# Key and query grams of a delta-rule kernel as four 64x64 quarters

### What does this kernel compute?

```python
k_n = k / (np.linalg.norm(k, axis=-1, keepdims=True) + 1e-06)
for t in range(S):
    kt, vt, bt = (k_n[:, :, t], v[:, :, t], beta[:, :, t, None])
    y[:, :, t] = np.einsum('bhd,bhde->bhe', q[:, :, t], state)
    v_old = np.einsum('bhde,bhd->bhe', state, kt)
    state = state + bt[:, :, :, None] * np.einsum('bhd,bhe->bhde', kt, vt - v_old)
...
h = x @ w_in
g = np.where(h > 0.0, h, alpha * (np.exp(np.minimum(h, 0.0)) - 1.0))
x = g @ w_out
...
h = x @ w_in
g = h * (1.0 / (1.0 + np.exp(-1.702 * h)))
return g @ w_out
```

### What does the change do?

A pair's gram was, for each row half, one product of 128 keys with 256 columns (keys, queries). It becomes three products on 64x64 tiles: the first 64 keys with columns 64 to 255 (192 columns, output partitions 0 to 63), the second 64 keys with the second halves of keys and queries (128 columns, output partitions 64 to 127), and the first keys with themselves (64 columns), whose result is written to output partitions 64 to 127, columns 0 to 63. The quarter of the second keys with the first queries is not formed (the mask zeroes it). `source` reads the first two diagonal blocks from partitions 64 to 127. `clear` has three steps: copy the block of sub-blocks 0 and 1 to partitions 0 to 31, zero it where it came from, zero the diagonal block of sub-block 2. In the first block the full product stays, and the first keys' own 64-column product is added over it. The mask is built for the new places, with two more memsets on GpSimd.

```diff
-CONSTS_POOL, CONSTS_DVE = 11, 3
+CONSTS_POOL, CONSTS_DVE = 13, 3
+CLEARS = 3
...
+def own_block(n):
+    rows, cols = SUB * n + HALF * (n < SUBS // 2), SUB * n
+    return slice(rows, rows + SUB), slice(cols, cols + SUB)
...
+            nc.gpsimd.memset(mask[0:HALF, 0, 0:HALF], 0.0).then_inc(consts_pool, 1)
+            nc.gpsimd.memset(mask[0:HALF, 0, HALF:P], 1.0).then_inc(consts_pool, 1)
...
-                    nc.scalar.mul(g_src[rows, :, heads], gq[rows, heads, 0, rows].rearrange("p h i -> p i h"),
+                    nc.scalar.mul(g_src[rows, :, heads], gq[own_block(sub)[0], heads, 0, own_block(sub)[1]].rearrange("p h i -> p i h"),
                                   -1.0).then_inc(g_src_ready, 1)
...
-                    nc.scalar.copy(gq[rows, :, 0, rows],
-                                   zero[rows, :].unsqueeze(2).to_broadcast([SUB, HEADS, SUB])).then_inc(diag_cleared, 1)
+                    if i == 0:
+                        nc.scalar.copy(gq[first, :, 0, second], gq[third, :, 0, second]).then_inc(diag_cleared, 1)
+                    else:
+                        act.wait_ge(diag_cleared, it * CLEARS + 1)
+                        nc.scalar.copy(gq[third, :, 0, second if i == 1 else third],
+                                       zero[third, :].unsqueeze(2).to_broadcast([SUB, HEADS, SUB])).then_inc(diag_cleared, 1)
...
             def gram_pair(i, it):
...
-                    for half in range(2):
-                        rows = slice(HALF * half, HALF * half + HALF)
-                        last = nc.tensor.matmul(banks[half][:, a * 2 * P:(a + 1) * 2 * P], kq_t[rows, p, 0, :],
-                                                kq_t[rows, p, :, :].rearrange("p a t -> p (a t)"), start=True, stop=True)
-                        if a == 1:
-                            last.then_inc(slot_filled, 1)
+                    for part in ("first", "second", "own"):
+                        for half in range(2):
+                            rows, ps = slice(HALF * half, HALF * half + HALF), banks[half][:, a * 2 * P:(a + 1) * 2 * P]
+                            flat = kq_t[rows, p, :, :].rearrange("p a t -> p (a t)")
+                            if part == "first":
+                                nc.tensor.matmul(ps[0:HALF, HALF:2 * P], kq_t[rows, p, 0, 0:HALF], flat[:, HALF:2 * P],
+                                                 start=True, stop=True)
+                            if part == "second":
+                                nc.tensor.matmul(ps[HALF:P, :].rearrange("p (a t) -> p a t", a=2)[:, :, HALF:P],
+                                                 kq_t[rows, p, 0, HALF:P], kq_t[rows, p, :, HALF:P], start=True, stop=True)
+                            if part == "own":
+                                last = nc.tensor.matmul(ps[HALF:P, 0:HALF], kq_t[rows, p, 0, 0:HALF], flat[:, 0:HALF],
+                                                        start=True, stop=True)
+                                if a == 1:
+                                    last.then_inc(slot_filled, 1)
...
             def first_gram(stage, i):
...
+                        if q == 0:
+                            last = nc.tensor.matmul(banks[half][HALF:P, a * P:a * P + HALF], kq_t[rows, p, 0, 0:HALF],
+                                                    kq_t[rows, p, 0, 0:HALF], start=True, stop=True)
...
-                    pe.wait_ge(diag_cleared, (it + 1) * SUBS)
+                    pe.wait_ge(diag_cleared, (it + 1) * CLEARS)
```

More of the change, by code:

```diff
@@ L87, in make_schedule @@
     at[FC] = [("resid", b) for b in range(RESID_BEFORE + 1, B)]
-    for n in range(SUBS):
+    for n in range(CLEARS):
         at[8 + n].append(("clear", n))
@@ L123, in make_first_block @@
     read = keys + [("source", (n, part)) for part in range(2) for n in range(SUBS)]
-    read += [("lanes", n) for n in range(3)] + [("clear", n) for n in range(SUBS)]
+    read += [("lanes", n) for n in range(3)] + [("clear", n) for n in range(CLEARS)]
     read += [("columns", r) for r in column_groups(23)] + [("inverse", 0)] + [("place", n) for n in range(SUBS)]
@@ L490, in _ @@
                                     pattern=[[1, P]], channel_multiplier=-1).then_inc(consts_pool, 1)
-            nc.gpsimd.affine_select(out=mask[:, 0, :], in_=mask[:, 0, :], compare_op=ALU.is_gt, fill=0.0, base=0,
-                                    pattern=[[-1, P]], channel_multiplier=1).then_inc(consts_pool, 1)
             nc.gpsimd.affine_select(out=mask[:, 1, :], in_=mask[:, 1, :], compare_op=ALU.is_gt, fill=0.0, base=0,
                                     pattern=[[1, P]], channel_multiplier=-1).then_inc(consts_pool, 1)
-            by_block = mask[:, 0, :].rearrange("p (i j) -> p i j", j=SUB)
+            by_block = mask[:, 0, :].rearrange("p (a i j) -> p a i j", a=2, j=SUB)
+            nc.gpsimd.affine_select(out=by_block, in_=by_block, compare_op=ALU.is_gt, fill=0.0, base=-HALF,
+                                    pattern=[[0, 2], [-SUB, 2], [-1, SUB]], channel_multiplier=1).then_inc(consts_pool, 1)
             pool.wait_ge(consts_pool, 6)
-            nc.gpsimd.affine_select(out=by_block, in_=by_block, compare_op=ALU.is_gt, fill=0.0, base=SUB,
-                                    pattern=[[SUB, SUBS], [0, SUB]], channel_multiplier=-1).then_inc(consts_pool, 1)
+            nc.gpsimd.affine_select(out=by_block, in_=by_block, compare_op=ALU.is_gt, fill=0.0, base=HALF + SUB,
+                                    pattern=[[0, 2], [SUB, 2], [0, SUB]], channel_multiplier=-1).then_inc(consts_pool, 1)
             pool.wait_ge(consts_pool, 7)
-            nc.gpsimd.affine_select(out=by_block, in_=by_block, compare_op=ALU.is_gt, fill=1.0, base=1,
-                                    pattern=[[-SUB, SUBS], [0, SUB]], channel_multiplier=1).then_inc(consts_pool, 1)
+            nc.gpsimd.affine_select(out=by_block, in_=by_block, compare_op=ALU.is_gt, fill=1.0, base=1 - HALF,
+                                    pattern=[[0, 2], [-SUB, 2], [0, SUB]], channel_multiplier=1).then_inc(consts_pool, 1)
+            pool.wait_ge(consts_pool, 8)
+            nc.gpsimd.memset(mask[0:HALF, 0, 0:HALF], 0.0).then_inc(consts_pool, 1)
+            nc.gpsimd.memset(mask[0:HALF, 0, HALF:P], 1.0).then_inc(consts_pool, 1)
             nc.gpsimd.memset(kq_t[:], 0.0).then_inc(consts_pool, 1)
@@ L548, in attention @@
                     emptied(act, *(("gram", 8 * part + 7) if it else ("gramK", 3)), it)
-                    nc.scalar.mul(g_src[rows, :, heads], gq[rows, heads, 0, rows].rearrange("p h i -> p i h"),
+                    nc.scalar.mul(g_src[rows, :, heads], gq[own_block(sub)[0], heads, 0, own_block(sub)[1]].rearrange("p h i -> p i h"),
                                   -1.0).then_inc(g_src_ready, 1)
                 if stage == "clear":
-                    rows = slice(SUB * i, SUB * i + SUB)
+                    first, second, third = (slice(SUB * n, SUB * n + SUB) for n in range(SUBS - 1))
                     act.wait_ge(g_src_ready, sources_before(it + 1))
-                    nc.scalar.copy(gq[rows, :, 0, rows],
-                                   zero[rows, :].unsqueeze(2).to_broadcast([SUB, HEADS, SUB])).then_inc(diag_cleared, 1)
+                    if i == 0:
[4 more added lines that the diff above has]
+                                       zero[third, :].unsqueeze(2).to_broadcast([SUB, HEADS, SUB])).then_inc(diag_cleared, 1)
                 if stage == "place":
@@ L640, in _ @@
                 attention(stage, i, 0)
-                if (stage, i) == ("clear", SUBS - 1):
+                if (stage, i) == ("clear", CLEARS - 1):
                     squares(1)
@@ L703, in attention @@
                     emptied(dve, "gramK", 7, it)
-                    nc.vector.tensor_scalar_mul(g_src[rows, :, half], gq[rows, half, 0, rows].rearrange("p h i -> p i h"),
+                    nc.vector.tensor_scalar_mul(g_src[rows, :, half], gq[own_block(i[0])[0], half, 0, own_block(i[0])[1]].rearrange("p h i -> p i h"),
                                                 -1.0).then_inc(g_src_ready, 1)
```

### Where does the old version spend its time?

The page is one execution under the profiler, slowest core; times in us unless marked ns, Lnnn a source line. Parts: engine busy times, 40 slices in busy tenths (PEclk is TensorE's granted clock), DMA queues, the critical chain, the costliest instruction groups (busy, mean ns, idle before and its releaser), DMA issues.

```text
span 1044.7 us, 21867 instructions
## 1 busy us (share of the span) xinstructions
PE 995.3 (95%) x8922; PEld 798.1 (76%) x8922; DVE 670.9 (64%) x1584; ACT 454.2 (43%) x678; POOL 75.0 (7%) x40
## 2 busy tenths in 40 slices
PE   5488899899999999999999999999999999999998
PEld 4375677668688878778878778888868887888887
DVE  7966699545678754668753669854559764454433
ACT  5143664553364543355443355353345354332422
POOL 5022101351000020000020000020000000000000
PEclk9689999999999999999999999999999999999999
DMA  8008586667766654867554856565757565477663
GB/s 243 0 11 236 180 263 221 227 203 199 237 180 169 189 159 125 243 165 191 169 161 135 229 165 192 168 173 138 194 155 191 156 188 159 130 226 196 189 194 102
DMA packets 79554, 184.06 MB, mean 176 GB/s; under 512 B 9056, under 2 KB 26464, under 8 KB 79456
## 3 DMA queue, kind: packets, MB, share of 16 engines
q1 hardware_dynamic: 79456, 182.68, 60.5%
HBM read 152.76 MB, written 29.88 MB: 175 GB/s over the span
## 4 chain that ended last, share of the span: by engine, by line
PE 86%; DVE 8%; ACT 3%; issue 2%; POOL 1%; DMA 0%; ACTq 0%; SPq 0%; DVEq 0%
PE y_ps L1069 35%; PE h_ps L1053 35%; PE slot L905 4%; PE slot L1013 3%; PE slot L967 2%; PE slot L982 1%; PE slot L992 1%; PE y_ps L893 1%; POOL w_hl L515 1%; DVE lanes L738 1%; DVE g_sb L814 1%; PE slot L958 1%; DVE inv_lane L744 1%; DVE gq L695 1%; PE slot L1023 1%
## 5 line engine op out<-in xcount | busy, mean ns | idle before, releaser
L1053 PE MATMUL h_ps<-x_hi,w_hl 128*128 128x512 f32 x1152 | 361.0, 397 | 12.9 <-POOL w_hl L515 7.1
L1069 PE MATMUL y_ps<-g_hi,w_hl 128*128 128x512 f32 x1152 | 366.0, 399 | 0.0
L1053 PEld LDWEIGHTS h_ps<-x_hi,w_hl 128*128 128x128 f32 x1152 | 211.4, 188 | 68.8 <-POOL w_hl L515 9.8
L606 ACT CAST g_hi<-g_sb 128x512 fp32r<-128x512 f32 x192 | 119.2, 621 | 316.4 <-DVE g_sb L814 160.2
L1069 PEld LDWEIGHTS y_ps<-g_hi,w_hl 128*128 128x128 f32 x1152 | 210.5, 188 | 50.1 <-issue 6.0
L1069 PE MATMUL y_ps<-g_lo,w_hl 128*128 128x512 f32 x576 | 225.4, 391 | 0.0
L1053 PE MATMUL h_ps<-x_lo,w_hl 128*128 128x512 f32 x576 | 222.0, 392 | 0.0
L828 DVE TENSOR_TENSOR g_lo<-g_sb,g_hi 128x512 fp32r<-128x512 f32 x192 | 132.8, 692 | 84.8 <-ACT g_hi L606 84.0
L819 DVE TENSOR_TENSOR g_sb<-h_ps,e_sb 128x512 f32<-128x512 f32 x96 | 66.2, 690 | 105.3 <-ACT e_sb L601 103.9
L1069 PEld LDWEIGHTS y_ps<-g_lo,w_hl 128*128 128x128 f32 x576 | 108.2, 188 | 24.0
L1053 PEld LDWEIGHTS h_ps<-x_lo,w_hl 128*128 128x128 f32 x576 | 108.2, 188 | 23.3
(11 more groups left out here) (109 smaller groups left out, 772.7 us busy)
## 6 DMA issues: line engine op xcount, KB each, us to landing
w_hl<-w_parts SPq DMA_DIRECT2D x320, 384.0 KB, 3.4
w_parts<-w_hl SPq DMA_DIRECT2D x32, 768.0 KB, 4.5
w_raw<-w_in SPq DMA_DIRECT2D x32, 192.0 KB, 4.4
w_raw<-w_out SPq DMA_DIRECT2D x32, 192.0 KB, 4.4
k_sb<-k_tok SPq DMA_DIRECT2D x6, 768.0 KB, 6.1
kq_t<-q_t SPq DMA_DIRECT2D x12, 384.0 KB, 6.3
v_sb<-v_tok SPq DMA_DIRECT2D x6, 768.0 KB, 7.7
y_out<-out_sb SPq DMA_DIRECT2D x18, 256.0 KB, 3.8
```

Of the source, the lines that this page charges most:

```text
L606: nc.scalar.copy(g_hi[:, g_buffer(s), :], g_sb[:]).then_inc(g_hi_ready, 1)
L1053: last = nc.tensor.matmul(h_ps[s % 2][:], w_hl[:, 0, ring, w, c * P:(c + 1) * P], x[:, m, c, :], start=(c, n) == order[0], stop=(c, n) == ...
L1069: last = nc.tensor.matmul(y_ps[c][:], w_hl[:, 1, ring, w, cols], g[:, g_buffer(s), :], start=f == 0 and n == 0, stop=f == FC - 1 and n == 2)
```

### What were the times without the change?

| | |
|---|---|
| median of 3 runs | 1045.44 us (1045.18 to 1047.53) |
| profiled execution | 1046.38 us, span 1044.7 us |
| busy share of PE, DVE, ACT, POOL | 95%, 64%, 43%, 7% |
| chain of waits, by engine | PE 86%, DVE 8%, ACT 3% |
| chain of waits, line 905 (grams of blocks 2 to 6) | 4% |
| TensorE waiting at line 905 for the eviction of line 695 | 1.3 us, 5 times |
| line 905, records of 256 columns | 320, busy 45.4 us |

### What happened to the run time?

Change in run time: +2.1%.

The changed kernel took 1067.61 us (1065.25 to 1068.92, 6 runs) against 1045.62 us: ratio 1.0206, 95% interval 1.0192 to 1.022, 22 us slower. The profiled execution has a span of 1067.2 us, 22.5 us over the one before.

A forecast was written before the change was run, and what follows sets the result against it. TensorE was taken to set the time in the steady blocks, with 86% of the chain of waits. 1045.4 - 8.8 (gram groups) + 0.7 (eviction waits) + 1.5 (first block) = 1038.8 us, range 1036 to 1047 us.

The forecast's parts named there:

- A steady group of grams: Line 905 grams in the steady blocks: quarters save 0.22 us a group, 8.8 us over 40 groups on the path.
- The waits for the evictions: Steady blocks, between gram groups: waits of 1.3 us in all grow little, 0.7 us allowed.
- The first block pays for the columns that it adds: First block's key grams: an extra 64-column product each, three groups on the chain by 0.5 us, start 1.5 us later.
- The strongest way to the other side: Steady gram groups: column halves do not overlap, 0.44 us more a group, 1064.5 us; slower in general had chance 0.16.
- Two memsets on GpSimd and three clears instead of four: GpSimd memsets end before anything waits for them, ScalarE clears are off the path; no time counted.

### Why was the prediction wrong?

The main cause: in the first block's key grams each 64x128 product is followed by a 64x64 product, so that the tile shape changes at every step: the row halves' products no longer run side by side, and from 17 us on TensorE runs at half its clock. VectorE's first read of the diagonal blocks came 30.2 us later, about 27.5 us of it by this order; the steady blocks gained 7.7 us. With that one addition on the kernel before, and nothing else of the change, the time went from 1046.2 to 1076.15 us (ratio 1.0286, 1.0269 to 1.0303). With the whole change kept and only the order altered, all full products (64x128) of a group first and its quarters (64x64) after them, it was 1041.12 us (ratio 0.9956, 0.9941 to 0.9971) instead of 1067.61 us.

The prediction was 1038.8 us, at most 1047. Its steps:

- *A steady group of grams goes from 1.06 to 0.84 us, since four quarters stream side by side.* Right: 0.83 us in the trace after, the two column halves starting 0.01 us apart.
- *The waits for the evictions grow by 0.7 us.* Small but short: from 1.3 to 2.6 us. The steady blocks gained 7.7 us in all (30.2 us later at the first block's diagonal blocks, 22.5 us later at the end), where 8.1 was forecast.
- *The first block pays for the columns that it adds, three groups by 0.5 us, 1.5 us.* This is the step that failed: that read came 30.2 us later. The price was the columns' alone; the changes of shape between single products, their lost overlap and the clock were put at nothing, and the order of the products was not looked at. The same products grouped by shape delayed that read from 21.10 to 23.75 us, 2.65 us (0.3 us of it from a later start); so 1.5 us was the right kind of size for the work, and the other 27.5 us or so are the alternation.
- *The strongest way to the other side is that the column halves do not overlap in the steady groups, 1064.5 us.* The number came near the measured one by chance. That mechanism did not occur.
- *Two memsets on GpSimd and three clears instead of four are off the path.* For the memsets this was wrong, by 0.3 us: GpSimd's last memset ended at 11.71 instead of 11.40 us, VectorE's step of `norm_eps` at 11.75 instead of 11.43, and the first gram of keys began at 14.35 instead of 14.03. That step takes 0.17 us in the later blocks and took 2.03 to 2.47 us here. In five of the six traces it ends 0.03 to 0.04 us behind the last memset, in the sixth as closely behind the one before it, after 0.73 us, and there the first gram began at 13.12 us. No run leaves the two memsets out alone. Against the three clears nothing in the runs speaks.

What the 30.2 us consist of. There are 32 alternations (16 pairs, two halves). At the full clock one took 0.67 us. Streaming explains little of it: before, two halves' full products followed each other every 0.22 us. By the rate of 0.86 ns a column, one alternation streams two records of 128 and two of 64 columns, 0.33 us if nothing runs beside it; the remaining 0.34 us are an estimate for the two changes. So two things are lost at once: the time of the change, and the overlap of the two row halves, since a product of the other shape stands between them. The weight loads fit this: in the alternation a product's load starts together with the product (both at 14.74 us), where among products of one shape it starts 0.11 us ahead (14.11 and 14.22). Against the 0.136 us that a full product took before (1.09 us for eight), 32 alternations at 0.67 us lose 17 us at the full clock, the quarters' own work included. The Trainium skill, "TensorEngine Tiling (Array Packing)", section Tiling Modes, says that a change of the tiling mode, not just of the tile, drains the engine. The trace agrees that the changes cost time, with 0.67 us for each alternation, and the order of the products shows it: 26.5 us between alternating and grouped. No run separates the change of shape as such from the lost overlap, and none alternates other shapes.

Then the clock fell. In the midst of the alternation, at 17 us, the granted clock went from 1.00 to 0.50 (from 2.4 to 1.2 GHz) and stayed there to 50.5 us, with matmul records over the whole stretch; one alternation then took 1.12 us. Only four of the 32 ran at 0.67 us; by these rows the 28 others lost 28 x 0.45 = 12.6 us to the clock, some two fifths of the 30. With the 17 us above and the 0.3 us of the memsets that makes about 30 us. The two kernels with the extra product alone show the same (clock 0.52 and 0.50 from 17 to 35 us); with the same products grouped, and with each full product issued twice, it stayed at 1.00 through the key grams. The busy share could not have shown this: TensorE is busy at 18.00 of 18.00 us while it runs at half the clock.

Ruled out: that a product waits for the one whose result it writes over (with the result written two pairs away the kernel still took 1073.89 us, one run), and that added products cost it (with each full product issued twice, more columns but one shape, it took 1049.83 us, ratio 1.004, 1.0025 to 1.0055). Not tried was holding the clock up during the alternation, so the division between the changes and the clock rests on the durations in the trace.

What the rows of before had to say: a gram group took 1.06 us for 0.88 us of streaming, and the prediction itself put the 0.18 us down to two changes of shape at its ends. Applied to the 32 alternations of the first block that price is 5.8 us; with the lost overlap (0.33 us serial against 0.17 us side by side, 32 x 0.16 = 5 us) about 11 us, beside the 1.5 us for the columns. These estimates do not reach 30 us, but 1045.4 - 8.1 + 1.5 + 11 is about 1050 us, and the forecast would have been a small loss.

### What carries over to other kernels?

When a change mixes tile shapes, look at the order in which the products are issued, not only at their columns: products of one shape together, and count the changes of shape. Here the alternation also took away the overlap of the row halves, and it went with half the clock while the busy share still read full; look at the granted clock of the stretch. The first block's grams run ahead of all MLP work, so nothing else hid the cost: one block's start (30.2 us) outweighed the gain of five blocks (7.7 us).

### What was not expected of the hardware?

- The granted clock halved in a stretch that the matmul records cover completely (18.00 us busy of 18.00, clock 0.50). In the kernel before it was 1.00 in the same stage (12 to 21.6 us) and fell, to 0.57, in the stretch behind it in which TensorE stood idle (busy 0.18 of 18.40 us).
- A change between 64x128 and 64x64 is dear when it stands between single products (0.67 us for a full product and a quarter of 64 columns), and cheap once in a group: eight full products and eight quarters took 1.09 and 0.62 us.
- A product that writes over the result of the one just before it follows without a gap: products of both row halves and their doubles followed one another every 0.22 us, the rate of the products alone.
- A step of VectorE that takes 0.17 us in the later blocks (`norm_eps`, 128x32) took 2.03 to 2.47 us in five traces and 0.73 us in the sixth while GpSimd ran its memsets, and in all six it ended within 0.04 us behind the end of one. By these rows two memsets of 0.14 us on an engine that seemed to be off the path moved the start by 0.3 us.
